# Chunks 0 and 1 of a delta-rule attention work on the keys as loaded: norms move into the betas and the values

## What was changed

For chunks 0 and 1 the keys are no longer divided by their norms. The transposes read them as loaded. The squared norms are the diagonal of the Gram matrix; the betas are divided by them (`scale_betas`, with the root from ScalarE for the 1e-06), and the values are multiplied by the norms (`scale_first_values` on ScalarE, 32 instructions of 48 columns, for chunk 0; `scale_values` on VectorE for chunk 1). A Newton step for the norm is made on GpSimd for chunk 0 and on VectorE for chunk 1. The values of step 0 are solved in front of the outer merge of step 1. Of the work of `first`, VectorE's take-over of chunk 1's diagonal blocks and ScalarE's square and third high part of the weights come later than before. The counts of filler matmuls (`keep_busy`) change.

```diff
-FIRST = ("Q0", "P0", "K1", "T1", "Q1", "P1", "X1", "T0", ("M1", 0), ("M1", 1), ("F1", 0), ("F1", 1), "V0", "KS1",
+FIRST = ("Q0", "P0", "K1", "T1", "Q1", "P1", "X1", "T0", ("M1", 0), ("M1", 1), ("F1", 0), "V0", ("F1", 1), "KS1",
          "V1", "YT0")
...
-SLOTS = [n % 4 for n in range(BASE)]
+SLOTS = [n % 4 for n in range(CONTENT[0, "V0", 0])] + [0, 1, 3, 0, 1, 2, 3, 0, 1]
...
+            if c == 1:
+                pool.wait_ge(betas_scaled, 2)
...
+        def first_sizes():
+            square, curve, half_curve, root, part = (sizes[:, 0, i, :] for i in (0, 4, 5, 6, 7))
+            pool.wait_ge(size_curve, 2)
+            pool.wait_ge(size_kept, 1)
+            nc.gpsimd.tensor_tensor(root, square, curve, ALU.mult).then_inc(size_step, 1)
+            pool.wait_ge(size_step, 1)
+            nc.gpsimd.tensor_tensor(part, root, root, ALU.mult).then_inc(size_step, 1)
+            pool.wait_ge(size_step, 2)
+            nc.gpsimd.tensor_tensor(part, square, part, ALU.subtract).then_inc(size_step, 1)
+            pool.wait_ge(size_step, 3)
+            nc.gpsimd.tensor_tensor(part, half_curve, part, ALU.mult).then_inc(size_step, 1)
+            pool.wait_ge(size_step, 4)
+            nc.gpsimd.tensor_tensor(root, root, part, ALU.add).then_inc(size_step, 1)
...
         clean(1)
+        first_sizes()
         scale_blocks(1)
         substitute(1)
...
+        def root_sizes(c):
+            act.wait_ge(blk_set, blocks_until(c))
+            act.wait_ge(zeroed, 1)
+            nc.scalar.activation(sizes[:, c, 1, :], squares_of_keys(c), ACT.Ln, bias=consts[:, 4:5]).then_inc(size_log, 1)
+            act.wait_ge(size_log, c + 1)
+            nc.scalar.activation(sizes[:, c, 2, :], sizes[:, c, 1, :], ACT.Exp, bias=consts[:, 2:3], scale=0.5).then_inc(size_root, 1)
+
+        def curve_sizes(c):
+            act.wait_ge(size_log, c + 1)
+            nc.scalar.activation(sizes[:, c, 4, :], sizes[:, c, 1, :], ACT.Exp, scale=-0.5).then_inc(size_curve, 1)
+            nc.scalar.activation(sizes[:, c, 5, :], sizes[:, c, 1, :], ACT.Exp, bias=consts[:, 3:4], scale=-0.5).then_inc(size_curve, 1)
+
+        def set_first_sizes():
+            act.wait_ge(size_step, 5)
+            nc.scalar.activation(sizes[:, 0, 3, :], sizes[:, 0, 6, :], ACT.Identity, bias=consts[:, 5:6]).then_inc(size_set, 1)
+
+        def scale_first_values(s):
+            res = values_of(0, s)[0]
+            await_values(act, 0, s)
+            act.wait_ge(by_row_set, 1)
+            for u in range(U):
+                last = copy(res[:, u, :], res[:, u, :], by_row[:, 0, s * U + u:s * U + u + 1])
+            last.then_inc(values_scaled, 1)
...
         def begin():
-            square_step(0)
-            square_step(1)
-            root(0)
-            square(1)
             take_beta()
             take_transposes(0, "T0", knT[:, fill_of(0, 0)])
-            act.wait_ge(kn_set, 2)
-            root(1)
             take_transposes(0, "T1", knT[:, fill_of(0, 1)])
             move_blocks(0, 0, 0)
             move_blocks(0, 0, 1)
             move_blocks(0, 1, 0)
-            act.wait_ge(blk_set, blocks_until(0))
+            root_sizes(0)
+            curve_sizes(0)
             take_upper(0, 0)
             take_upper(0, 1)
...
             take_transposes(0, "Q0", qT)
+            set_first_sizes()
...
                 move_blocks(1, 0, h)
+            scale_first_values(0)
+            scale_first_values(1)
             for n in range(2):
                 high_weights(n)
-            square(2)
-            high_weights(2)
             fill_first_diagonal(0, 1)
             fill_first_diagonal(0, 0)
+            root_sizes(1)
+            take_outer(0, 0)
             fill_first_diagonal(1, 1)
-            take_outer(0, 0)
+            fill_first_diagonal(1, 0)
             take_outer(0, 1)
-            fill_first_diagonal(1, 0)
             act.wait_ge(filled, cid(0, "V0", 1) + 1)
             act.wait_ge(blk_set, blocks_until(1))
             take_upper(1, 0)
+            curve_sizes(1)
             act.wait_ge(diag_set, 8)
             take_first_y(0)
+            square(2)
+            high_weights(2)
             take_first_y(1)
...
-                dve.wait_ge(inv_clean, 1)
-                dve.wait_ge(blk_set, 1)
-                nc.vector.tensor_copy(flat(inv_0[:, :, :])[:, 0:BLK * BLK:BLK + 1], beta_blk[:, :]).then_inc(betas_laid, 1)
...
+        def scale_betas(c):
+            dve.wait_ge(blk_set, blocks_until(c))
+            nc.vector.tensor_copy(sizes[:, c, 0, :], squares_of_keys(c)).then_inc(size_kept, 1)
+            dve.wait_ge(size_kept, c + 1)
+            dve.wait_ge(size_root, c + 1)
+            nc.vector.scalar_tensor_tensor(out=sizes[:, c, 2, :], in0=sizes[:, c, 2, :], scalar=1e-12, in1=sizes[:, c, 0, :],
+                                           op0=ALU.add, op1=ALU.add).then_inc(beta_step, 1)
+            dve.wait_ge(beta_step, 2 * c + 1)
+            nc.vector.reciprocal(sizes[:, c, 2, :], sizes[:, c, 2, :]).then_inc(beta_step, 1)
+            dve.wait_ge(beta_step, 2 * c + 2)
+            nc.vector.tensor_tensor(beta_blk[:, :], beta_blk[:, :], sizes[:, c, 2, :], ALU.mult).then_inc(betas_scaled, 1)
+
+        def lay_betas():
+            dve.wait_ge(inv_clean, 1)
+            dve.wait_ge(betas_scaled, 1)
+            nc.vector.tensor_copy(flat(inv_0[:, :, :])[:, 0:BLK * BLK:BLK + 1], beta_blk[:, :]).then_inc(betas_laid, 1)
+
+        def sizes_by_row(c):
+            dve.wait_ge(size_set, c + 1)
+            nc.vector.transpose(by_row[:, c, :], sizes[:, c, 3, :]).then_inc(by_row_set, 1)
+
+        def second_sizes():
+            square, whole, curve, half_curve, root, part = (sizes[:, 1, i, :] for i in (0, 3, 4, 5, 6, 7))
+            step = lambda n: dve.wait_ge(size_step, 5 + n)
+            dve.wait_ge(size_curve, 4)
+            nc.vector.tensor_tensor(root, square, curve, ALU.mult).then_inc(size_step, 1)
+            step(1)
+            nc.vector.tensor_tensor(part, root, root, ALU.mult).then_inc(size_step, 1)
+            step(2)
+            nc.vector.tensor_tensor(part, square, part, ALU.subtract).then_inc(size_step, 1)
+            step(3)
+            nc.vector.tensor_tensor(part, half_curve, part, ALU.mult).then_inc(size_step, 1)
+            step(4)
+            nc.vector.scalar_tensor_tensor(out=whole, in0=part, scalar=1e-6, in1=root, op0=ALU.add, op1=ALU.add).then_inc(size_set, 1)
+            sizes_by_row(1)
+
+        def scale_values(c, s):
+            await_values(dve, c, s)
+            dve.wait_ge(by_row_set, c + 1)
+            res = values_of(c, s)[0]
+            nc.vector.tensor_tensor(res[:, :, :], res[:, :, :], by_row[:, c, s * U:s * U + U].unsqueeze(2).to_broadcast([P, U, D]),
+                                    ALU.mult).then_inc(values_scaled, 1)
...
         def first_solve():
-            dve.wait_ge(blk_set, 2)
-            dve.wait_ge(betas_laid, 1)
+            dve.wait_ge(betas_scaled, 1)
             nc.vector.tensor_tensor(blk[:, :, :], blk[:, :, :],
                                     beta_blk[:, :].unsqueeze(2).to_broadcast([P, BLK, BLK]), ALU.mult).then_inc(first_step, 1)
+            lay_betas()
+            dve.wait_ge(betas_laid, 1)
             for j in range(BLK - 1):
+                if j == 20:
+                    sizes_by_row(0)
...
-            reduce_step(0)
-            reduce_step(1)
-            factors(0)
-            reduce(1)
-            factors(1)
             dve.wait_ge(beta_taken, 2)
             take_diagonal(0)
+            scale_betas(0)
             first_solve()
...
             turn_solved(0)
-            take_diagonal(1)
             turn_inverse(0)
             take_inner(0, 0)
+            take_diagonal(1)
+            scale_betas(1)
             take_inner(0, 1)
+            take_delta(0, 0, "V0")
             dve.wait_ge(consts_set, 3)
-            mask_scores(0, "P0", pT, cid(0, "M1", 0))
-            take_delta(0, 0, "V0")
+            mask_scores(0, "P0", pT, cid(0, "F1", 0))
             take_rest(0, 1, "KS1")
...
             reduce(2)
+            second_sizes()
             yield
             low_weights(3)
             yield
             factors(2)
+            scale_values(1, 0)
...
+            scale_values(1, 1)
             take_rest(1, 1, "KS1")
...
-                await_values(pe, 0, 0)
-                pe.wait_ge(scores_masked, 1)
+                pe.wait_ge(values_scaled, scaled(0, 0))
...
-            pe.wait_ge(kn_set, c + 2 if c else s + 1)
+            if c < 2:
+                pe.wait_ge(k_loaded[2 * c + s], 64)
+            else:
+                pe.wait_ge(kn_set, c - 1)
...
+            pe.wait_ge(consts_set, 1)
+            keep_busy(cid(0, "T0", 0), 2)
             pe.wait_ge(beta_loaded, 16)
-            pe.wait_ge(consts_set, 1)
             for g in range(STEPS):
                 for p in range(2):
                     last = mm(bank[4][C * p:C * p + C, g * 2 * U:(g + 1) * 2 * U], beta_rows[:, g * C:g * C + C],
```

(68 more changed lines are left out.)

## The program it belongs to

```python
k_n = k / (norm(k, axis=-1) + 1e-06)
for t in range(768):
    y[t] = q[t] @ state
    v_old = k_n[t] @ state
    state = state + beta[t] * outer(k_n[t], v[t] - v_old)
h = x @ w_in                       # x: y as 3072 x 384, w_in: 384 x 2048
x = (relu(h) + log1p(exp(-abs(h)))) @ w_out
h = x @ w_in2
out = (h * cos(h)) @ w_out2
```

## The kernel as it stood

| what | us |
|---|---|
| median of 3 runs | 988.76 (988.19 to 989.17) |
| profiled execution, its own time | 987.93 |
| its span | 986.1 |
| TensorE busy over the span | 957.4 |
| TensorE busy in 0 to 75 | 51.88 |
| TensorE busy in 75 to 100 | 24.99 |
| VectorE busy in 75 to 100 | 22.78 |
| chunk 0: first to last of the 31 rounds on VectorE | 23.32 to 46.68 |
| first product of the layers starts | 71.23 |

### Profiler output for the unedited kernel

The page is one execution under the profiler, slowest core; times in us unless marked ns, Lnnn a source line. Parts: engine busy times, 40 slices in busy tenths (PEclk is TensorE's granted clock), DMA queues, the critical chain, the costliest instruction groups (busy, mean ns, idle before and its releaser), DMA issues.

```text
span 986.1 us, 23576 instructions
## 1 busy us (share of the span) xinstructions
PE 957.4 (97%) x10026; PEld 797.8 (81%) x10026; DVE 728.7 (74%) x1130; ACT 517.3 (52%) x850; POOL 322.4 (33%) x416
## 2 busy tenths in 40 slices
PE   4889999999999999999999999999999999999998
PEld 3778888788888888888788888888888888888897
DVE  5979886877777686857645768868778778688775
ACT  5755745464554557345545545555455455554543
POOL 3089359606920880395002882100101001000000
PEclk9789999999999999999999999999999999999999
DMA  9313132003100310201007211001102001010011
GB/s 216 63 47 86 34 82 66 17 18 67 50 1 19 66 49 2 49 31 22 18 3 256 64 33 64 1 1 29 37 1 65 0 15 50 1 31 3 1 33 32
DMA packets 110679, 42.50 MB, mean 43 GB/s; under 512 B 89040, under 2 KB 105936, under 8 KB 110576
## 3 DMA queue, kind: packets, MB, share of 16 engines
q1 hardware_dynamic: 105984, 39.73, 16.2%
q10 hardware_dynamic: 4592, 1.28, 0.7%
HBM read 31.56 MB, written 9.44 MB: 42 GB/s over the span
## 4 chain that ended last, share of the span: by engine, by line
PE 87%; DVE 10%; ACT 1%; issue 1%; DMA 0%; SPq 0%; DVEq 0%; ACTq 0%
PE quad L1897 16%; PE bank L1875 8%; PE bank L1877 8%; PE bank L1876 8%; PE quad L1904 8%; PE bank L1897 8%; PE quad L1875 4%; PE quad L1876 4%; PE quad L1877 4%; PE bank L1904 3%; DVE blk L1048 2%; PE bank L1429 1%; PE quad L1895 1%; DVE inv L1154 1%; DVE delta L1151 1%
## 5 line engine op out<-in xcount | busy, mean ns | idle before, releaser
L1382 DVE TENSOR_TENSOR g_lo<-tmp,g_hi 128x512 fp32r<-128x512 f32 x186 | 148.0, 795 | 6.4
L1875 PE MATMUL bank<-x_hi,wi_hi 128*128 128x512 f32 x372 | 146.5, 394 | 0.0
L1877 PE MATMUL bank<-x_hi,wi_lo 128*128 128x512 f32 x372 | 145.0, 390 | 0.0
L1876 PE MATMUL bank<-x_lo,wi_hi 128*128 128x512 f32 x372 | 145.0, 390 | 0.0
L1897 PE MATMUL quad<-g_hi,wo_hi 128*128 128x512 f32 x368 | 143.6, 390 | 0.0
L1897 PE MATMUL quad<-g_hi,wo_lo 128*128 128x512 f32 x368 | 143.4, 390 | 0.0
L577 POOL TENSOR_TENSOR inv<-inv,blk 128x31 f32<-128x31 f32 (+15 forms) x155 | 115.2, 743 | 12.2
L1904 PE MATMUL quad<-g_lo,wo_hi 128*128 128x512 f32 x368 | 117.3, 389 | 0.0
L937 ACT ACTIVATE tmp<-bank,consts 128x512 f32<-128x512 f32 x72 | 49.7, 690 | 119.0 <-PE bank L1877 119.0
L614 POOL TENSOR_TENSOR x_lo<-x_raw,x_hi 128x1536 fp32r<-128x1536 f32 x6 | 23.2, 3862 | 269.2 <-ACT x_hi L646 269.2
L1380 DVE CAST g_hi<-tmp 128x512 fp32r<-128x512 f32 x186 | 95.6, 514 | 19.0
(11 more groups left out here) (229 smaller groups left out, 1945.1 us busy)
## 6 DMA issues: line engine op xcount, KB each, us to landing
stage<-in_moe_w_in SPq DMA_DIRECT2D x32, 192.0 KB, 3.1
stage<-in_moe_w_out SPq DMA_DIRECT2D x8, 768.0 KB, 5.2
qn<-in_q SPq DMA_DIRECT2D x24, 192.0 KB, 3.7
x_t<-x_res SPq DMA_DIRECT2D x6, 768.0 KB, 3.6
x_raw<-x_t SPq DMA_DIRECT2D x6, 768.0 KB, 5.0
res_v<-in_v SPq DMA_DIRECT2D x22, 192.0 KB, 3.7
out_x<-res SPq DMA_DIRECT2D x160, 24.0 KB, 1.5
kn<-in_k SPq DMA_DIRECT2D x32, 96.0 KB, 3.1
```

Source lines behind the costliest of these rows:

```text
L1382: nc.vector.tensor_tensor(lo, g, hi.bitcast(FP32), ALU.subtract).then_inc(g_ready, 1)
L1875: mm(dst, wi_hi[:, ft, kt, :], hi[:, kt, :], start=(kt == 0), stop=False)
L1876: mm(dst, wi_hi[:, ft, kt, :], lo[:, kt, :], start=False, stop=False)
L1877: last = mm(dst, wi_lo[:, ft, kt, :], hi[:, kt, :], start=False, stop=(kt == KT - 1))
```

## A guess before measuring

TensorE was taken as nearly always busy from 71.23 us on, so the lead-in chain bounds the gain: first product 3.2 us earlier, less 0.7 us of TensorE waits, gives 2.5 us, so 986.2 us, range 984.0 to 988.4.

## On the chip

Run time went up by 0.61%.

| what | before | after |
|---|---|---|
| median on the device, us | 988.72 | 995.35 |
| executions | 988.19 to 989.17 | 993.33 to 996.32 |
| ratio to before, 95% interval | | 1.0061 (1.0047 to 1.0075) |
| profiled execution, us; its span | 987.93; 986.1 | 993.33; 991.6 |
| chunk 0's first round on VectorE starts | 23.32 | 18.39 |

The account below looks back on a forecast made before the run.

Parts of the forecast that it names:

- The transposes and the Gram blocks come 5 to 6 us earlier: Lead-in: transposes, no longer waiting for scaled keys, start at about 7.4 instead of 13.06 us; Gram blocks some 6.4 us earlier.
- The added chain in front of the rounds: Lead-in, before VectorE's rounds: square copied, logarithm, exponential, sum, reciprocal, product and laying of the betas add 1.7 us together.
- VectorE's solve: Lead-in: VectorE ends its solve 4.4 us earlier; turning the inverse before chunk 1's blocks gives 1.2 us more.
- ScalarE ... ends these near 49.5: Lead-in: ScalarE's 32 value instructions (about 7.4 us) and two weight copies end near 49.5, after the inverse near 46.5.
- the diagonal fill gains 2.5 us: Lead-in: the diagonal fill, at 51.97 us before, starts 2.5 us earlier, limited by ScalarE's work ending near 49.5.
- Values ahead of the outer merge give 1.2 us: Lead-in: putting the values before the outer merge gains another 1.2 us towards the first product.
- gain 3.2 us: End of the lead-in: the first product of the layers starts about 3.2 us earlier.
- 0.7 us of TensorE waits: Layers: VectorE's about 3 us of new work, where busy 22.78 of 25 us, costs 0.7 us of TensorE waits.
- GpSimd's later end holds VectorE, 991 us at worst: Layers: GpSimd's late end of chunk 1's rounds holds VectorE and the gate products for 6 us; slower by over 0.2%: 0.07.

## Looking back

### Why the prediction was wrong

The prediction was 986.2 us, range 984.0 to 988.4; the kernel took 995.35 us, 0.6% more than before.

**The main cause of the slowdown is that two engines, VectorE and ScalarE, had no room for the work that the change gave them where it was put.** VectorE got 3.5 us of norm steps and value scaling between 75 and 105 us, where it was already 22.8 of 25 us busy; leaving out chunk 1's norm step and value scaling brought 995.35 down to 991.21 us. ScalarE's queue in the lead-in (the stretch before the first product of the layers), lengthened by 7.3 us of value scaling and held up by late queries, hid the earlier inverse; loading the queries first and nothing else brought it to 991.36 us. Both together gave 985.73 us. With the queries first, the norm step and the values moved to places with room, fewer fillers (matmuls that only keep TensorE busy) and the 1e-06 term left out of chunk 1's betas, the kernel took 985.60 us, 0.32% (0.19 to 0.46) less than the kernel before; so the work could stay, where there was room for it.

- *The transposes and the Gram blocks come 5 to 6 us earlier.* Right: 7.47 against 13.06, the blocks' transpose at 14.04 against 20.77. The added chain in front of the rounds was sized right too (the first round at 18.39; 4.9 us earlier; expected 4.7), and VectorE's solve ended 4.9 us earlier (4.4 expected). The inverse was turned at 45.86, as forecast (46.5).
- *"ScalarE ... ends these near 49.5", so the diagonal fill gains 2.5 us.* This step failed. The 32 instructions took 7.3 us (7.4 expected) and the two copies the expected time, but the queue reached them at 42.2, not at about 39, which 49.5 less 7.4 and 2.9 us implies. In the kernel before it was at that point at 43.7, so the prediction had shifted it forward by nearly the 5 us of the keys, as if nothing else held it. TensorE waited 4.5 us for the queries of the second step, which SyncE issues behind weight pieces, values and later keys, and ScalarE stood 4.6 us for what TensorE makes of them. The fills began at 52.29 against 51.97. In the profile of the kernel before TensorE never stood for those queries, since it came to them later (31.73 us). In a second profile of the same changed kernel they landed 2.5 us later still, and the first product moved from 73.0 to 75.8 us. With the queries loaded first, it came at 68.98, 2.2 us ahead of the kernel before.
- *Values ahead of the outer merge give 1.2 us.* This term did not arrive, and an unforeseen wait stands in its place: VectorE stood 3.94 us for ScalarE's root of chunk 1 and did the last block transpose of chunk 0 behind it, and the values stood behind that. With that root left out the values of step 0 began 1.1 us earlier (57.44 instead of 58.51) and the first product 2.2 us, in one profile each; the total, 993.54 us, is not clear of the changed kernel's noise. In sum the lead-in did not gain 3.2 us but lost 1.8.
- *"0.7 us of TensorE waits" in the layers.* The term was mis-sized by a factor of five. The prediction had the two numbers (3 us of new work, 22.8 of 25 busy) and let most of it be absorbed. It was not: TensorE lost 2.6 us between 75 and 100 and 3.7 us over the layers. Three of the five small instructions of the norm step took 0.50, 0.53 and 0.78 us instead of 0.2, beside GpSimd's rounds (that the rounds are the reason was not tried there). With the work left out the loss behind the first product was zero.
- *GpSimd's later end holds VectorE, 991 us at worst.* GpSimd began its rounds 6.6 us later (58.90 against 52.35; 3 forecast) and ended 7.3 us later (107.15), but VectorE was 4.9 us later itself and asked at 107.94. When VectorE's work was left out, it waited 2.48 us for GpSimd and TensorE lost nothing. The danger was seen in the right place and blamed on the wrong engine, and even the 991 us given for it was too low.
- *The clock* was not in the prediction, and its price is open. With fillers in both waits for queries it stayed at 2.4 GHz through the first wait (1.00 against 0.50 at 18 to 21 us) but not through the second, where the fillers themselves delayed the queries' transposes to 33.22 us; the kernel took 998.14 us, not less than the 996.79 us beside it. But two profiles with the queries loaded first, whose programs are the same up to the first product, differ in the granted clock from 30 to 39 us (1.00 and 0.56), and the one at the full clock has ScalarE at the values 3.0 us and the first product 1.7 us earlier.

Not settled: the 3.7 us of the layers in the changed kernel are 2.6 us that TensorE stood between 75 and 100 us and about 1 us spread over 100 to 300 us; no run splits the norm step from the value scaling. A run that kept all the work, with chunk 1's norm step in a wait of VectorE in the lead-in and its values on ScalarE, closed the gaps in its profile (TensorE busy for 25.00 of 25 us), and yet its median stayed at 995.50 us; why is not known. Nor was it tried why the queries' landing varies by 2.5 us or what sets an execution's clock. The spread is not the queries' alone: with the queries first the changed kernel still spread from 988.48 to 994.84 us.

### What to carry to other kernels

When a change shortens one chain, list what else the next consumer's queue waits for before you shift that queue forward: a load that was never waited for can be the next limit (4.5 us of waiting here). Compare the spread of two kernels only over many executions: four of the kernel before spread over 1 us, ninety over 4.8. Work moved to an engine that is over 90% busy in a stretch can be paid in full, as the 3.5 us here were; put it into a wait that the timeline names, and check what stands behind that wait (the norm step in front of the last x cost 1.6 us, in the wait for the first deltas nothing that could be seen). A limit may hide a second one right behind it: taking ScalarE's values away moved the diagonal fills 4.4 us forward and the first product hardly (72.8 us), until the fillers were cut too (70.5 us). Then look at the time as well, which was no better for it: both kernels are at 1.0034 of the kernel before.

### What the runs showed of the hardware

With chunk 0's values scaled on GpSimd, two of its instructions, of 1.50 and 1.63 us, met VectorE's rounds. VectorE's timeline in the run that took 987.51 us (values on GpSimd, norm step and chunk 1's values moved, fewer fillers):

```profile
34.92 0.39 DVE L1254 TENSOR_TENSOR delta<-blk,inv 128x231 f32<-128x231 f32 x1
35.34 1.55 DVE L1257 TENSOR_TENSOR inv<-inv,delta 128x231 f32<-128x231 f32 x1
36.93 1.54 DVE L1254 TENSOR_TENSOR delta<-blk,inv 128x220 f32<-128x220 f32 x1
38.51 0.39 DVE L1257 TENSOR_TENSOR inv<-inv,delta 128x220 f32<-128x220 f32 x1
```

Two instructions of 0.4 us took 1.55 and 1.54 us, one for each of GpSimd's (which start at 35.14 and 36.60), and those before and behind them took their usual 0.39 us. The Trainium skill, "SBUF — State Buffer", section "SBUF: two separate sides", says so: the port pair the two share is "an exclusive lock, not a bandwidth split", and a VectorE instruction with two SBUF inputs takes part in it against a GpSimd instruction that reads SBUF. The trace agrees: each of the two VectorE instructions lasted about as long as GpSimd's beside it, 2.3 us lost on the chain for 3.1 us of work on an idle engine. The run with only this edit shows the same pair (1.55 and 1.54 us).

SyncE issues its loads one after another, and the time of that adds up. In the changed kernel the eight loads of the first keys took it 5.61 us (0.7 us each), the first values' two loads 4.41 us at 12.38 us, and two later value loads only 1.31 us at 70.16 us, so the price of an issue is not fixed. The second queries were issued at 25.54 us for this reason. The first ones were issued by 12.34 us and transposed at 17.67, so they were also slow to land: 5.3 us, where the page of the profile gives 3.6 us as the median of all query loads. Which of the two matters more was not separated. The Trainium skill, "DMA: Bandwidth & Descriptors", section "Issuing engines are not separate DMA queues", calls the time an engine takes to issue usually small relative to the transfer. For one load the trace agrees (0.7 us against a median of 3.0 us to landing for the keys); for the row of eight, 5.61 us, it is not small, and whatever is queued behind the row pays it. Changing only the order of issue was worth 4.0 to 5.4 us in the changed kernel and nothing in the kernel before.
